# Gathers of x two macros ahead and four PSUM banks between the layers, in an attention and two-layer MoE kernel

## The diff under test

`macro_x(1)` is issued right behind `macro_x(0)`, in front of the gates. In the loop, `macro_x(e + 2)` is issued ahead of the last scatter of macro e, in place of `macro_x(e + 1)` ahead of all of them. The index buffers are four. The transposes between the layers rotate over four PSUM banks.

```diff
-        idx_m = [sb(f"idx_m{i}", [P, MTX], i32) for i in range(3)]
+        idx_m = [sb(f"idx_m{i}", [P, MTX], i32) for i in range(4)]
...
+        X2_BANKS = 4
...
                 def column(e, h):
-                    return (idx_m[e % 3] if e else ids)[:, h:h + 1]
+                    return (idx_m[e % 4] if e else ids)[:, h:h + 1]
 
                 def macro_x(e, r0):
                     if e:
                         wait(s["xm_ps"], MT * e)
-                        for h in range(MT if e > 3 else 0):
-                            wait(s[f"ym_out{h}"], 16 * (e - 2))
-                        g.tensor_copy(idx_m[e % 3][:, 0:MT], ids[:, bass.ds(r0 + MT * e, MT)]).then_inc(s["idx_m"], 1)
+                        for h in range(MT if e > 4 else 0):
+                            wait(s[f"ym_out{h}"], 16 * (e - 3))
+                        g.tensor_copy(idx_m[e % 4][:, 0:MT], ids[:, bass.ds(r0 + MT * e, MT)]).then_inc(s["idx_m"], 1)
...
                 macro_x(0, r0)
+                macro_x(1, rest_before(pool, L, 1))
                 wait(g_out, 16 * (L + 1))
                 gather(gate_r[:], ids[:, 0:1], g_dram[L], s["yr_out"])
                 for e in range(NX):
                     macro_y_ready(e, r0)
                     r1 = rest_before(pool, L, e + 1)
-                    if e + 1 < NX:
-                        macro_x(e + 1, r1)
                     if e:
                         wait(s["xr_in"], 16 * (r0 + e))
                     rest_x(r0 + e, r0, r0 + MT * (e + 1))
                     for h in range(MT):
                         wait(s["ym_ev"], MT * e + h + 1)
                         scatter(y_rows, column(e, h), ym[h][:], s[f"ym_out{h}"])
+                        if h == MT - 2 and e + 2 < NX:
+                            macro_x(e + 2, rest_before(pool, L, e + 2))
...
                     for t in range(NT):
                         pe.wait_ge(x2_in[t], 16)
-                        if t >= 2:
-                            pe.wait_ge(rx_ev, t - 1)
+                        if t >= X2_BANKS:
+                            pe.wait_ge(rx_ev, t - X2_BANKS + 1)
                         for kk in range(KD):
-                            last = te.transpose(ps[:, t % 2, kk * P:(kk + 1) * P], x_sb[:, t, kk * P:(kk + 1) * P], ident[:])
+                            last = te.transpose(ps[:, t % X2_BANKS, kk * P:(kk + 1) * P], x_sb[:, t, kk * P:(kk + 1) * P], ident[:])
```

More of the change, by code:

```diff
@@ L629, in _ @@
                 a.activation(x2T_hi[t // LG % 2][:, :, t % LG * P:(t % LG + 1) * P],
-                             ps[:, t % 2, :].rearrange("p (k n) -> p k n", n=P), ACT.Copy).then_inc(rx_hi, 1)
+                             ps[:, t % X2_BANKS, :].rearrange("p (k n) -> p k n", n=P), ACT.Copy).then_inc(rx_hi, 1)
                 if t > LG and t % LG == 1:
@@ L824, in x2_low @@
                 w = slice(t % LG * P, (t % LG + 1) * P)
-                v_.tensor_tensor(x2T_lo[t // LG % 2][:, :, w], ps[:, t % 2, :].rearrange("p (k n) -> p k n", n=P),
+                v_.tensor_tensor(x2T_lo[t // LG % 2][:, :, w], ps[:, t % X2_BANKS, :].rearrange("p (k n) -> p k n", n=P),
                                  x2T_hi[t // LG % 2][:, :, w].bitcast(f32), ALU.subtract).then_inc(rx_ev, 1)
```

## The computation

```python
# attention with hash buckets: only queries and keys of one bucket meet
scores = np.where(q_bucket[..., :, None] == k_bucket[..., None, :], scale * q @ kT, -1e9)
x = softmax(scores) @ v                      # (2, 8, 768, 64) -> x: (1536, 512)
# layer 0: each token goes to one of 8 experts
h = np.maximum(x[mask] @ w1[e], 0.0)         # 512 -> 1024
out[mask] = gate_w[mask, None] * (h @ w2[e]) # 1024 -> 512
# layer 1: each token goes to its two best experts, by noisy logits of layer 0's output
out[mask] += top2_w[mask, k, None] * (h @ w2[e])
```

## Baseline

| | us |
|---|---|
| median of three runs | 944.32 |
| all three | 944.51, 938.66, 944.32 |
| profiled execution | 936.66 |
| its span, first to last instruction | 934.9 |
| TensorE busy | 814.9 (87%) |
| VectorE, ScalarE, GpSimd busy | 521.0, 423.3, 249.4 |
| mean granted TensorE clock | 0.945 of full speed |

### One profiled run, no edit

The page is one execution under the profiler, slowest core; times in us unless marked ns, Lnnn a source line. Parts: engine busy times, 40 slices in busy tenths (PEclk is TensorE's granted clock), DMA queues, the critical chain, the costliest instruction groups (busy, mean ns, idle before and its releaser), DMA issues.

```text
span 934.9 us, 12557 instructions
## 1 busy us (share of the span) xinstructions
PE 814.9 (87%) x4560; PEld 650.9 (70%) x4560; DVE 521.0 (56%) x884; ACT 423.3 (45%) x689; POOL 249.4 (27%) x247
## 2 busy tenths in 40 slices
PE   4899999999990789999996617998989898989997
PEld 2566666666650679999985407787789787879795
DVE  4787877877747566666663385343255362436221
ACT  5667776777763444544442414242143241424110
POOL 2000000000001324444451007144264462536331
PEclk9899999999996799999999857998999999999999
DMA  5415212220002756666665306335173561345110
GB/s 176 167 69 190 73 59 87 103 81 4 21 1 76 275 187 226 228 224 227 223 222 192 105 0 197 111 93 191 36 259 112 192 237 68 112 170 161 56 47 34
DMA packets 50039, 123.62 MB, mean 132 GB/s; under 512 B 10337, under 2 KB 12385, under 8 KB 49712
## 3 DMA queue, kind: packets, MB, share of 16 engines
q1 hardware_dynamic: 35488, 87.21, 27.8%
q0 software_dynamic: 12032, 29.02, 8.9%
q10 hardware_dynamic: 2448, 6.46, 1.8%
HBM read 109.34 MB, written 17.92 MB: 136 GB/s over the span
## 4 chain that ended last, share of the span: by engine, by line
PE 67%; DVE 9%; DMA 7%; POOL 7%; issue 6%; ACT 2%; POOLq 1%; ACTq 0%; DVEq 0%; SPq 0%
PE ps L1224 25%; PE ps L1242 11%; PE ps L1051 8%; PE ps L1074 7%; PE ps L1060 6%; DMA xm<-x_tokens,idx_m 4%; PE ps L1268 2%; POOL ym L364 2%; PE ps L1196 2%; POOL gate_m L364 2%; PE ps L1041 2%; PE ps L1087 1%; DMA raw<-in_moe_w 1%; DVE row_low L719 1%; DMA xm<-x_tokens,ids 1%
## 5 line engine op out<-in xcount | busy, mean ns | idle before, releaser
L579 ACT ACTIVATE w_hi<-raw 128x1024 fp32r<-128x1024 f32 x124 | 129.2, 1055 | 94.1 <-PE ps L1224 74.9
L916 DVE TENSOR_TENSOR w_lo<-raw,w_hi 128x1024 fp32r<-128x1024 f32 x120 | 145.7, 1226 | 39.4 <-ACT w_hi L579 39.0
L1242 PE MATMUL ps<-xTm_hi,w_hi 128*128 128x256 f32 (+1 forms) x512 | 159.9, 312 | 2.9 <-ACT xTm_hi L567 2.9
L1242 PE MATMUL ps<-xTm_lo,w_hi 128*128 128x256 f32 (+1 forms) x512 | 159.5, 312 | 0.0
L1242 PE MATMUL ps<-xTm_hi,w_lo 128*128 128x256 f32 (+1 forms) x512 | 159.4, 311 | 0.0
L1224 PE MATMUL ps<-w_hi,hT_hi 128*128 128x512 f32 x320 | 131.2, 410 | 3.2 <-DVE hT_lo L926 3.2
L1224 PE MATMUL ps<-w_lo,hT_hi 128*128 128x512 f32 x320 | 127.7, 399 | 0.0
L1224 PE MATMUL ps<-w_hi,hT_lo 128*128 128x512 f32 x320 | 127.4, 398 | 0.0
L719 DVE TENSOR_REDUCE row_low<-ps 128x1 f32<-128x768 f32 x96 | 91.7, 955 | 45.3 <-PE ps L1051 44.7
L1051 PEld LDWEIGHTS ps<-K,Q 128*128 128x128 f32 (+1 forms) x384 | 67.6, 196 | 63.0 <-issue 34.9
L471 ACT ACTIVATE probs<-ps,exp_in 128x768 f32<-128x768 f32 x96 | 95.2, 991 | 22.1 <-DVE exp_in L723 21.4
(11 more groups left out here) (225 smaller groups left out, 1157.6 us busy)
## 6 DMA issues: line engine op xcount, KB each, us to landing
raw<-in_moe_w SPq DMA_DIRECT2D x128, 512.0 KB, 4.8
rows_K<-in_k SPq DMA_DIRECT2D x8, 768.0 KB, 4.3
rows_Q<-in_q SPq DMA_DIRECT2D x8, 768.0 KB, 5.8
v<-in_v SPq DMA_DIRECT2D x8, 384.0 KB, 3.5
out<-xr ACTq DMA_DIRECT2D x1, 3072.0 KB, 14.7
x_tokens<-x_sb ACTq DMA_DIRECT2D x2, 1536.0 KB, 5.1
x_sb<-x_tokens SPq DMA_DIRECT2D x12, 256.0 KB, 5.2
K<-row_bits_K SPq DMA_DIRECT2D x24, 24.0 KB
```

What stands on the lines that cost most here:

```text
L579: a.activation(w_hi[E % 2][:, c, :], raw[:, c % RING, :], ACT.Copy).then_inc(split_hi, 1)
L916: v_.tensor_tensor(w_lo[E % 2][:, c, :], raw[:, c % RING, :], w_hi[E % 2][:, c, :].bitcast(f32), ALU.subtract).then_inc(split_lo, 1)
L1242: last = te.matmul(ps[:, n % UP_BANKS, j * TW:(j + 1) * TW], w_[par][:, kk, f], x_[:, kk, 0:TW], start=(kk == 0 and m == 0), stop=(kk == K ...
```

## Measured

Change in run time: -3.2%.

The changed kernel takes 913.43 us (median of 908.81, 912.32, 914.55 and 914.68) where the kernel before takes 943.47: a ratio of 0.968, 95% interval 0.963 to 0.973. The profiled execution of the changed kernel took 914.68 us, span 912.9, the slowest of its four; that of the kernel before (936.66 us) was faster than all four of its timed ones. So the two traces are only 22.0 us apart, and the medians 30.

The account below looks back on a forecast made before the run. It took TensorE as the bound, idle in layer 1 for x gathers late in GpSimd's queue. 24.2 + 0.45 + 0.2 = 24.9 us gave 919.4 from the median, 911.8 from the profiled execution; middle 916, range 908 to 927.

Parts of the forecast that it names:

- Part 1: x gathers of macro e+2 ahead of macro e's last scatter: 24.2 us from layer 1's stretches, 24.7 with layer 0.
- The 0.45 us of layer 0: Layer 0's last x prefetch is late: 12.31 us where the macro before has 11.86; the excess goes.
- The moved block: Copy, wait and three x gathers ahead of GpSimd's last scatter delay old-output gathers 0.6 to 4.3 us; cost 0.
- The cover: Slack for late old-output rows in layer 1: 5.7 us before VectorE wants them, 11 before TensorE waits.
- Layer 0 on the DMA side: Layer 0's x gathers move to the down stage's end; cost 0, bounds -1 to +1 us per macro, seven macros.
- The clock term: In layer 1, 6 of the 24.2 us are matmuls at the lower clock level after waits, and go too.
- only the idle time goes: Rival: the clock falls somewhere else in layer 1, 6 us come back, 922 us; chance 0.10.
- Part 2: Four PSUM banks for the 12 transposes between the layers: 0.2 us, bounds 0 and 1.6, clock 1 either way.
- The sign that I gave: Between the layers: transpose waits 0.3 us or less, and the stretch to the last logits shorter by under 1 us.
- From the profiled execution to the median: Extra clock falls behind three waits explain 4.8 of 7.7 us up to the median; the change removes them too.
- The first macros of the layers: In front of each layer, macro 1's x gathers go ahead of the gate gathers; cost 0.
- rival 1: Old-output gathers become the bound in GpSimd's queue; TensorE waits 2 us in each of seven macros, 930 us; chance 0.07.

Follow-up runs that it names:

- the first run: Four PSUM banks alone for the transposes between the layers, x gathers as before, on the kernel before: 937.31 us, ratio 0.9957.

## Afterwards

### Why the prediction was right

It gave 916 (908 to 927), and the time was 913.4.

- *Part 1, 24.2 us from layer 1.* Right, to 0.1 us on the traces: 24.3. The mechanism was shown from both sides, by the queue made longer and by the one line moved. The 14.5 us of queue against 19 of cover describe three of the six waits (macros 3, 4 and 6). Before the other three a rest tile lies between the macros, on GpSimd and on TensorE: there x is gathered 29.1 us behind the last scatter, and comes as late.
- *The 0.45 us of layer 0.* The stretch in question went from 12.31 to 11.86.
- *The moved block costs nothing.* The last scatter was forecast 0.6 us late at least (the sum as written gives 0.5), and is 0.6 late; the last gather of old outputs was forecast 0.6 to 4.3 us late, and is 0 to 2.1. The cover that I named for them, 11 us before TensorE, was tried: a delay of 5.5 us cost that macro nothing, and one of 13.3 us made TensorE wait.
- *Layer 0 on the DMA side, 0.* Right in size, with a misreading: I took the earlier trace rows for full load in the old and the new place of the x gathers. Its digits are 0 to 7 in the first 3 us and 0 from 389.0 to 393.2. In the changed kernel the gathers start at that lull (390.05 and 391.41), and the DMA share of the same stretch, 1.44 us later there, is 0.33 instead of 0.01.
- *The clock term.* The prediction left a chance of 0.10 that only the idle time goes. The rows after exclude it for this trace: the clock is 1.00 in all seven stretches, and the rest of layer 1 is 1.0 us longer. With the wait filled it stayed at 1.00 as well. The Trainium skill, "TensorE: Matmul & The Clock Gate", section "HAM oscillation — how this bites in real kernels", which puts this cost on waits for data, agrees with these traces; that not every wait of 2.6 to 3.4 us was followed by a fall stays so.
- *Part 2, 0.2 us (0 to 1.6), and 1 either way for the clock.* 1.3 us between the means of five and nine traces, 0.3 between the trace of before and that of after: inside the bounds, but the value of 0.2 left out what came of it. The first logits start 0.6 us earlier, not 0.2, and the clock, which I named and put at nothing, gives 1.0 there and takes 1.3 at the end. The sign that I gave, a stretch to the last logits shorter by under 1 us, failed for their start (1.6) and holds for their end (0.3). The interval of the first run leaves 1 to 7 us; the gathers with two banks are as fast as with four. Its size is not settled beyond that.
- *From the profiled execution to the median.* The weakest step, and the one that decided the number. I held that slower executions of the kernel before have more clock falls behind its waits, and that these go too. The first run's trace bears that out for 2.6 us (26.8 against 24.2). But I took the rest of the scatter for the same, and it is not: the changed kernel has no waits there and still scatters by 5.9 us, and over the traces the first macro of layer 0 varies by 5.1 us. The gain between medians, 30 us and 31.6 when measured again, was larger than the 24.9 of the sum and than the 28 that I settled on. What the remaining us are in a median execution of the kernel before was not traced. The mean granted clock of every execution is on record, though: those of the kernel before of up to 938 us have 0.943 to 0.952, those of 944 us and more 0.933 to 0.942. So the slower ones did have more time at the lower level, as the step has it; in which stage, the record does not show.
- The first macros of the layers were costed at nothing, which holds; the stretch that cost 19.0 us in the changed kernel's trace was scatter.
- The rule of the Trainium skill, "SBUF — State Buffer", section "Who interferes with whom", was named for rival 1. In the changed kernel's trace the gathers and scatters of GpSimd that start beside a low-part split of weights take 1.7 us in the median, up to 2.2, and all others 1.0 to 1.1, as it would have it; the traces do not show what blocks them.

### What to carry to other kernels

When a gather is late by a few us every round, count what stands ahead of it in the queue of its engine and put it in front of what is needed later: one moved line gave here what two macros of lead gave. Price a wait on TensorE with the matmuls behind it, which may run at half clock, and look up which work covers each queue that is pushed back; here it was good for more than three gathers and not for nine. An in-order engine with two kinds of work has the same fault in small: the evacuation that TensorE waits for goes ahead of the split that nobody waits for yet, and then the next evacuation too.

### What the runs showed of the hardware

TensorE was faster with more to do: 72 matmuls more in its waits, 17 us of work, and 6 us less in all, because the clock stayed at 1.00 in those stretches. The level can also differ between executions of one kernel at the same place: the last logits between the layers took 1.92 us in one trace of the changed kernel and 1.11 in another, behind the same wait of 1.41 us. And a gather or scatter of 128 rows holds GpSimd for 1.0 to 1.1 us where VectorE splits no weights, and for 1.7 us in the median where it does (the changed kernel's trace).
